# One remainder by 512 bytes for TensorE's large operands, and five moves in the written order of VectorE, TensorE and ScalarE

## The chip, the cores and the metric

The kernel runs on one core of one Trainium2 chip. The metric is the device time of one execution in microseconds (us), the median of several. A core has a matrix engine (TensorE, PE in the profile; its weight loads are the rows PEld), three elementwise engines (VectorE or DVE, ScalarE or ACT, GpSimd or POOL), a queue engine (SyncE or SP) that issues most DMAs, an on-chip memory of 128 partitions (SBUF), and eight banks per partition in which matmuls accumulate (PSUM). Engines run their own lists of instructions in order and wait for each other by semaphores.

## The reference

Three layers on 3072 tokens (4 sequences of 768) of 512 features, all in float32:

```python
# attention: q, k, v of shape (4, 8, 768, 64); the first 4 keys and a window of 128 are kept
scores = q @ k.T / 8;  scores = where(keep, scores, -1e9)
a = exp(scores - max);  a = a / (sum(a) + 1e-9);  x = a @ v
# first MLP: w1, w2 (512, 1024), w3 (1024, 1024), w_out (1024, 512)
x = ((x @ w1) * (x @ w2)) @ w3 @ w_out
# experts: each token goes to one of 8, chosen by its logits
logits = x @ w_gate + modality_bias[modality_id]
e = argmax(logits);  gate = softmax(logits)[e]
out = gate * (relu(x @ W1[e]) @ W2[e])          # W1 (8, 512, 1024), W2 (8, 1024, 512)
```

## The kernel before, in words

**Precision and the large products.** Every large product is made of three matmuls. Each operand is split into a high and a low part in the type float32r, and a product is hi x hi + hi x lo + lo x hi (`triple`, `triple_w`, lines 366 to 376). One operand of a matmul is loaded into the array first (stationary, 128 columns, the PEld rows), the other then streams through it (moving). While a matmul streams, the next weights are loaded. The families, with the names that this document uses:

| family | what | stationary | moving | columns | matmuls |
|---|---|---|---|---|---|
| fold | w3 @ w_out, once at the start | `w3T_even`, `w3T_odd` | `w12` | 512 | 192 |
| a, b | x @ w1 and x @ w2, rounds k = 0 to 7 per group | `w12` | `xT_w` | 384 | 1536 |
| x2 | (a * b) @ (w3 @ w_out), tiles j = 0 to 2 | `uT_w` | `w_fold` | 512 | 576 |
| h | expert rows @ W1, k = 0 to 7 per unit | `ew` | `uT_w` (as `xT_hi`, `xT_lo`) | 256 | 1152 |
| y | relu(h) @ W2, two tiles per unit | `uT_hi`, `uT_lo` | `ew` | 512 | 576 |

**Where the operands lie.** Buffers are laid out in the order of their `sb(...)` lines, some on top of each other in time. Every slice that a large matmul takes is 512 bytes, or a multiple, from the start of its buffer, so a buffer's remainder by 512 bytes is that of all its operands. It is 128 for `w12`, `w_fold`, `ew`, `uT_hi` and `uT_lo`; 96 for `xT_w`; 192 for `uT_w`, `w3T_even` and `w3T_odd`.

**Stages.** The fold comes first, with the first three tiles' attention between its pieces. A tile is 128 tokens; three make a group of 384. For each of eight groups g (the loop at line 1422 on TensorE, 1735 on ScalarE, 2377 on VectorE), TensorE runs a and b for g, and in between the attention of the next group's tiles ta, tb and tc: scores, the turning of the probabilities (`attn_probsT`), and values. Then x2 for g. The routing of group g - 1 runs inside: VectorE finds each token's expert, TensorE a rank by matmul (`route_rank`), GpSimd sends the rows to DRAM, sorted by expert. The eighth group has no attention beside it. Then come units of 256 rows of one expert: two written out (0 and 1), ten or so more in a loop, each h and then y. A table of units is worked out by some fifty small VectorE instructions (lines 2508 to 2626) beside units 0 and 1.

**The order around the change.** All orders are written by hand. After the turned probabilities, `take_probsT` on VectorE copies them masked, then the sinks' part (line 2141), for which the values wait (line 1159). `turn_q` and `turn_k` (lines 2052 and 2059) turn the next tile's queries and keys by 32x32 transposes; ScalarE then scales the queries (`scale_q`), and the scores wait for both. ScalarE takes x of a tile from PSUM (`take_x`), VectorE adds the other half (`sum_x`), SyncE stores it to DRAM and loads it back in another order, and ScalarE and VectorE split it into `xT_w` (`mlp_x`): the next group's first a waits for all three tiles. `take_k_sinks` copies the first four keys of a new sequence into six places. `first_expert` finds the fullest expert from a small `count` product in the seventh group. In unit 1, `turn_x` turns the rows that DMAs have brought, ScalarE takes the high part, and `unit_x` on VectorE the low part, for which h waits.

Of the kernel before, what the change touches and what calls it, by code (L numbers as in the profile page):

```python
# [13 lines left out]
F32 = mybir.dt.float32  # L14
# [8 lines left out]
P = 128  # L23
# [6 lines left out]
def build(nc, q, k, v, n_sink, window, w1, w2, w3, w_out, modality, w_gate, bias, ew1, ew2, out):  # L30
# [43 lines left out]
    with ctx:  # L74
# [12 lines left out]
        with ExitStack() as early:  # L87
# [28 lines left out]
            of_head = sb("of_head", [3 * SINKS * H, H], F32, early)  # L116
            x_out = sb("x_out", [P, DM], F32, early)
            with ExitStack() as startup:
                scratch = sb("scratch", [P, 12, P], F32, startup)
                bias_1 = sb("bias_1", [P, TILES, E], F32, startup)  # L120
                mod_raw = sb("mod_raw", [P, TILES, 2], I32, startup)
                mod_bit = sb("mod_bit", [P, TILES], I32, startup)
                mod_f = sb("mod_f", [P, TILES], F32, startup)
                mod_not = sb("mod_not", [P, TILES], F32, startup)
# [25 lines left out]
        x_in = sb("x_in", [P, 2, ROW])  # L150
        row_out = sb("row_out", [P, 2, ROW])

        with ExitStack() as startup:
# [15 lines left out]
        unread = sb("unread", [P, DM], BF16)  # L169
        gate_32 = sb("gate_32", [P, 32])  # L170
        gate_sb = sb("gate_sb", [P, KD, E])
        part_i = sb("part_i", [P, 2], I32)
        part_f = sb("part_f", [P, 2])
        ident = sb("ident", [P, P])
        before = sb("before", [P, P], BF16)
        ones = sb("ones", [P, P], BF16)
# [6 lines left out]
        token_no = sb("token_no", [P, TILES])  # L183
        bias_b = sb("bias_b", [P, 2, E])
        bias_t = sb("bias_t", [P, TILES, E])
# [909 lines left out]
        def _(pe):  # L1095
# [326 lines left out]
            for g in range(GROUPS - 1):  # L1422
# [16 lines left out]
                mlp_b(g, 5)  # L1439
                attn_probsT(tb)  # L1440
                if g > 0:
                    route_rank(g - 1)
                mlp_a(g, 6)
                mlp_half(g, 1, 6, (0, 1))
# [4 lines left out]
                mlp_b(g, 7)  # L1449
                mlp_x2(g, 0, 0, 1, 2, 3)  # L1450
                if g == GROUPS - 2:
                    count(first_full, GROUPS - 2)
                attn_probsT(tc)
                mlp_x2(g, 1, 0, 1)
                attn_values(tc)
                mlp_x2(g, 1, 2, 3)
                mlp_x2(g, 2, 0, 1, 2, 3)
# [81 lines left out]
        def _(act):  # L1539
# [16 lines left out]
            def scale_q(t):  # L1556
                act.wait_ge(qk_turned, t.turns + 2)
                act.activation(qT[:, :, :], qT[:, :, :], ACT.Copy, scale=SCALE).then_inc(q_ready, 1)

            def exps(t, g):  # L1560
# [174 lines left out]
            for g in range(GROUPS - 1):  # L1735
# [53 lines left out]
                logit(g, 1, 0)  # L1789
                mlp_x(tb)  # L1790
                logit(g, 2, 0)
                take_x(tc)
                logit(g, 3, 0)
                if g < GROUPS - 2:
                    scale_q(group_tile(g + 2, 0))
                mlp_x2(g, 1)
                logit(g, 0, 1)
                logit(g, 1, 1)
# [128 lines left out]
        def _(ve):  # L1927
# [137 lines left out]

            def take_k_sinks(t, b):

                if t.by_pe:
                    ve.wait_ge(right_empty, 2 * t.no + 1)
                else:  # L2070
                    ve.wait_ge(qk_turned, t.turns + 4)
                src = keys[:, 0, :, SEEN + SINKS:SEEN + 2 * SINKS]
                for par in range(2):
                    ve.tensor_copy(keys[:, par, :, 0:2 * SEEN].rearrange("p c (a n) -> p c a n", a=2)[:, :, :, 0:SINKS],
                                   src.unsqueeze(2).broadcast_to([P, PAIRS, 2, SINKS]))
                    o = ve.tensor_copy(keys[:, par, :, 2 * SEEN:2 * SEEN + SINKS], src)
                o.then_inc(k_sink_ready, 1)
# [247 lines left out]
            t = [Tile(n // QB, n % QB) for n in range(TILES)]  # L2325
            take_k_sinks(t[0], 0)
            tables()
# [49 lines left out]
            for g in range(GROUPS - 1):  # L2377
# [33 lines left out]
                if tb.i == 1:  # L2411
                    take_v_sinks(tb.b)
                turn_q(tc)
                mlp_u(g, 5)
                take_probsT(tb, 0)
                take_probsT(tb, 1)
                if g > 0:
                    take_rank(g - 1)
                turn_k(tc)
                mlp_u(g, 6)  # L2420
# [8 lines left out]
                sum_x(tb)  # L2429
                mlp_x(ta)  # L2430
                if g == GROUPS - 2:
                    first_expert()
                take_probsT(tc, 0)
                take_probsT(tc, 1)
                after = group_tile(g + 2, 0) if g < GROUPS - 2 else None
# [4 lines left out]
                if after:  # L2440
                    turn_k(after)
                if after and after.i == 0:
                    take_k_sinks(after, after.b)
                logit(g, 4, 0)
# [116 lines left out]
            op(ve.tensor_tensor(slot_b[:, :, :], slot_a[:, :, :], inner(base, by_unit), ALU.mult))  # L2561
            op(ve.tensor_reduce(f[1], slot_a[:, :, :], AX.X, ALU.add))
            done()
            op(ve.tensor_reduce(f[0], slot_b[:, :, :], AX.X, ALU.add))
# [6 lines left out]
            op(ve.tensor_scalar(rows_i[:, 0, :], f[0], float(PAD_ROW), None, ALU.add))  # L2571
            turn_x(1, 0)
            turn_x(1, 1)
            unit_x(1, 0)
            unit_x(1, 1)
            done()
# [144 lines left out]
```

## Time and profile before

| | us |
|---|---|
| median of 3 runs (877.99 to 878.91) | 878.01 |
| the profiled execution | 878.74 |
| its span, first to last instruction | 877.1 |
| busy PE, PEld | 854.4, 770.6 |
| busy DVE, ACT, POOL | 660.2, 448.8, 363.2 |

The profile is that of one execution. A row of a timeline gives an instruction's start and length; matmuls are pipelined and the ends of their rows are modelled, so the length of a matmul's row is longer than the time from one start to the next, and a PE that is busy all the time is not a PE at its peak. How fast a run of matmuls goes is therefore read from starts. Idle time is put down to the engine whose semaphore came last. The stretches used are the fold (to about 83 us), the groups (some 65 us each, to 540), the last group (to 594), and the units from there on.

### The profile page before, as it was taken

What the parts mean: (1) busy time and instruction counts of PE and PEld (TensorE: products, weight loads), DVE (VectorE), ACT (ScalarE), POOL (GpSimd) and SP (SyncE); (2) the same over time, 40 slices, a digit from 0 to 9 for tenths busy, and PEclk for the clock granted to TensorE, in tenths of its full rate; (3) what the DMA queues carried; (4) which work ended last, traced back from release to release, by engine and by line L of the source; (5) the groups of instructions that cost most, each with busy time, mean ns of one, the idle gap of its engine ahead of it and who ended that gap; (6) DMA issues with size and microseconds to landing.
All of it is one profiled execution on the core that took longest, in us unless ns stands there. A gap on an engine that the chain in (4) does not pass through costs nothing.

```text
span 877.1 us, 21594 instructions
## 1 busy us (share of the span) xinstructions
PE 854.4 (97%) x7372; PEld 770.6 (88%) x7372; DVE 660.2 (75%) x1428; ACT 448.8 (51%) x1135; POOL 363.2 (41%) x433
## 2 busy tenths in 40 slices
PE   7999999999999999999999999999999999999996
PEld 6788998988998988998988988989899999999994
DVE  6777777886887887888887884447877777777774
ACT  3455445645645736645636635343355555555555
POOL 2451237657647757648658657321100000000001
PEclk9999999999999999999999999999999999999999
DMA  8644723234234224234224222062471113511111
GB/s 234 200 141 161 253 85 116 91 94 132 62 99 128 89 99 131 62 106 121 85 94 127 65 94 86 13 228 61 146 241 48 48 48 96 191 48 48 48 49 37
DMA packets 100935, 94.38 MB, mean 108 GB/s; under 512 B 52078, under 2 KB 75120, under 8 KB 100848
## 3 DMA queue, kind: packets, MB, share of 16 engines
q1 hardware_dynamic: 95648, 79.33, 30.3%
q0 software_dynamic: 4192, 13.66, 4.2%
q8 instruction: 50, 0.82, 0.4%
q10 hardware_dynamic: 1008, 0.27, 0.1%
q14 instruction: 37, 0.30, 0.1%
HBM read 67.73 MB, written 25.58 MB: 106 GB/s over the span
## 4 chain that ended last, share of the span: by engine, by line
PE 57%; DVE 18%; issue 8%; POOL 7%; ACT 6%; SPq 2%; DMA 2%; POOLq 0%; DVEq 0%; ACTq 0%
ACT scores L1567 4%; PE misc L369 3%; PE misc L370 3%; PE misc L368 3%; PE acc_a L374 3%; PE acc_a L376 3%; PE acc_a L375 3%; PE acc_b L374 3%; PE acc_b L376 3%; PE acc_b L375 3%; POOL padding L994 2%; PE attn L368 2%; POOL product_a L994 2%; PE attn L370 2%; PE attn L369 2%
## 5 line engine op out<-in xcount | busy, mean ns | idle before, releaser
L1066 POOL DMA_INDIRECT out<-row_out,ids_i x24 | 25.4, 1058 | 221.0 <-DVE row_out L2301 209.4
L942 POOL TENSOR_TENSOR scores<-scores,row_inv 128x256 f32<-128x256 f32 x96 | 65.1, 699 | 112.2 <-DVE row_inv L2121 112.2
L1541 ACT ACTIVATE ew<-raw_e 128x1024 fp32r (+1 forms) x92 | 93.3, 1051 | 12.4 <-issue 10.8
L374 PE MATMUL acc_a<-xT_w,w 128*128 128x384 f32 x256 | 88.4, 345 | 1.6 <-issue 1.3
L374 PE MATMUL acc_b<-xT_w,w 128*128 128x384 f32 x256 | 88.1, 344 | 0.7 <-DVE ab L2173 0.4
L376 PE MATMUL acc_a<-xT_w,w 128*128 128x384 f32 x256 | 86.2, 337 | 0.0
L376 PE MATMUL acc_b<-xT_w,w 128*128 128x384 f32 x256 | 86.2, 337 | 0.0
L375 PE MATMUL acc_b<-xT_w,w 128*128 128x384 f32 x256 | 86.2, 337 | 0.0
L375 PE MATMUL acc_a<-xT_w,w 128*128 128x384 f32 x256 | 86.2, 337 | 0.0
L1567 ACT ACTIVATE scores<-scores,neg_max 128x132 f32<-128x132 f32 x192 | 75.1, 393 | 15.2 <-DVE neg_max L2111 15.2
L1541 ACT ACTIVATE uT_w<-ab 128x384 fp32r<-128x384 f32 x64 | 33.2, 519 | 84.7 <-DVE ab L2173 84.7
L994 POOL TENSOR_TENSOR product_a<-row_out,gate_rows 128x512 f32<-128x512 f32 x42 | 54.6, 1300 | 37.2 <-ACT row_out L1541 35.9
L2283 DVE TENSOR_TENSOR ew<-raw_e,ew 128x1024 fp32r<-128x1024 f32 x48 | 55.8, 1220 | 17.4 <-ACT ew L1541 17.4
L1637 ACT ACTIVATE product_a<-product_a 128x512 f32<-128x512 f32 x63 | 39.5, 626 | 37.9 <-POOL product_a L994 37.9
L2289 DVE TENSOR_TENSOR ew<-raw_e,ew 128x1024 fp32r<-128x1024 f32 x44 | 53.5, 1219 | 4.2 <-ACT ew L1541 4.1
L994 POOL TENSOR_TENSOR padding<-row_out,gate_rows 128x512 f32<-128x512 f32 x42 | 55.1, 1313 | 0.0
L374 PEld LDWEIGHTS acc_a<-xT_w,w 128*128 128x128 f32 x256 | 48.2, 188 | 6.6 <-issue 6.3
L374 PEld LDWEIGHTS acc_b<-xT_w,w 128*128 128x128 f32 x256 | 48.3, 189 | 4.3 <-issue 2.0
L2178 DVE TENSOR_TENSOR uT_w<-ab,uT_w 128x384 fp32r<-128x384 f32 x48 | 39.8, 830 | 16.0 <-ACT uT_w L1541 15.6
L375 PEld LDWEIGHTS acc_a<-xT_w,w 128*128 128x128 f32 x256 | 48.3, 189 | 0.0
L375 PEld LDWEIGHTS acc_b<-xT_w,w 128*128 128x128 f32 x256 | 48.3, 189 | 0.0
L376 PEld LDWEIGHTS acc_a<-xT_w,w 128*128 128x128 f32 x256 | 48.2, 188 | 0.0
(407 smaller groups left out, 2960.1 us busy)
## 6 DMA issues: line engine op xcount, KB each, us to landing
raw_e<-in_moe_w SPq DMA_DIRECT2D x24, 512.0 KB, 8.1
raw<-in_moe_w SPq DMA_DIRECT2D x16, 512.0 KB, 5.7
gate_rows<-gate_T SPq DMA_DIRECT2D x30, 256.0 KB, 4.3
v_nat<-in_v SPq DMA_DIRECT2D x24, 256.0 KB, 3.2
x_mid<-x_out SPq DMA_DIRECT2D x24, 256.0 KB, 2.1
x_in<-x_mid SPq DMA_DIRECT2D x24, 256.0 KB, 2.6
x_in<-routed SPq DMA_DIRECT2D x96, 64.0 KB, 1.9
q_nat<-in_q SPq DMA_DIRECT2D x80, 64.0 KB, 2.2
```

The costliest lines, as they stand in the source:

```text
L368: pe.matmul(o, hiT, hi, start=start, stop=False, skip_group_check=True)
L369: pe.matmul(o, hiT, lo, start=False, stop=False, skip_group_check=True)
L370: return pe.matmul(o, loT, hi, start=False, stop=stop, skip_group_check=True)
L374: pe.matmul(o, w_hi, x_hi, start=start, stop=False, skip_group_check=True)
L375: pe.matmul(o, w_hi, x_lo, start=False, stop=False, skip_group_check=True)
L376: return pe.matmul(o, w_lo, x_hi, start=False, stop=stop, skip_group_check=True)
L942: pool.tensor_tensor(p, p, row_inv[:, at].unsqueeze(2).broadcast_to([P, 4, HALF]), ALU.mult).then_inc(probs_normal, 1)
L994: pool.tensor_tensor(products[n % 2], rows_out[j][:, 0:DM], gate_homes[slot_of[e]], ALU.mult).then_inc(product_done, 1)
L1541: return act.activation(o, i, ACT.Copy)
L1567: act.activation(p, p, ACT.Exp, bias=neg_max[:, h:h + 1], accum_out=row_sum[:, h:h + 1]).then_inc(exp_done, 1)
L2283: ve.tensor_tensor(ew[:, 1, at], raw_chunk(buf, 0, c), ew[:, 0, at].bitcast(F32), ALU.subtract).then_inc(e1_lo, 1)
L2289: ve.tensor_tensor(ew[:, 3, at], raw_chunk(buf, 1, c), ew[:, 2, at].bitcast(F32), ALU.subtract).then_inc(e2_lo, 1)
```

## The change

Two things are done. First, the layout: 32 bytes (`to_row_512`) are put in front of `xT_w`, and three small buffers of 448 bytes together (`before`, `gate_32`, `bias_b`) are moved from behind the large ones to in front of `uT_w` and its neighbours. The remainders by 512 become 128 for `xT_w`, `uT_w`, `w3T_even` and `w3T_odd` too. `ident`, the moving operand of TensorE's transposes, goes from 32 to 352. No instruction changes by it.

Second, five pieces of work are moved: on VectorE `turn_q` of the third tile behind the second tile's turned probabilities and the rank; on TensorE the rank products behind the seventh round of a; on ScalarE `take_x` of the third tile before a logit, and with it the key sinks from VectorE to ScalarE, as six copies in place of four; in the seventh group the count and the first expert, with two pieces of x2; and in the table `turn_x` and `unit_x` of unit 1 upwards.

```diff
             x_out = sb("x_out", [P, DM], F32, early)
+            sb("to_row_512", [P, 8], F32, early)
...
         row_out = sb("row_out", [P, 2, ROW])
+        before = sb("before", [P, P], BF16)
+        gate_32 = sb("gate_32", [P, 32])
+        bias_b = sb("bias_b", [P, 2, E])
...
# TensorE, the loop over groups
                 attn_probsT(tb)
+                mlp_a(g, 6)
                 if g > 0:
                     route_rank(g - 1)
-                mlp_a(g, 6)
...
-                mlp_x2(g, 0, 0, 1, 2, 3)
-                if g == GROUPS - 2:
+                if g < GROUPS - 2:
+                    mlp_x2(g, 0, 0, 1, 2, 3)
+                    attn_probsT(tc)
+                    mlp_x2(g, 1, 0, 1)
+                    attn_values(tc)
+                    mlp_x2(g, 1, 2, 3)
+                else:
+                    mlp_x2(g, 0, 0, 1, 2)
                     count(first_full, GROUPS - 2)
-                attn_probsT(tc)
-                mlp_x2(g, 1, 0, 1)
-                attn_values(tc)
-                mlp_x2(g, 1, 2, 3)
+                    attn_probsT(tc)
+                    mlp_x2(g, 0, 3)
+                    mlp_x2(g, 1, 0)
+                    attn_values(tc)
+                    mlp_x2(g, 1, 1, 2, 3)
                 mlp_x2(g, 2, 0, 1, 2, 3)
...
# ScalarE
+            def take_k_sinks(t):
+                act.wait_ge(qk_turned, t.turns + 4)
+                src = keys[:, 0, :, SEEN + SINKS:SEEN + 2 * SINKS]
+                for par in range(2):
+                    for block in range(3):
+                        o = copy(keys[:, par, :, block * SEEN:block * SEEN + SINKS], src)
+                o.then_inc(k_sink_ready, 1)
...
                 mlp_x(tb)
+                take_x(tc)
                 logit(g, 2, 0)
-                take_x(tc)
                 logit(g, 3, 0)
...
                 mlp_x2(g, 1)
+                if after and after.i == 0:
+                    take_k_sinks(after)
...
# VectorE, the loop over groups
-                turn_q(tc)
                 mlp_u(g, 5)
                 take_probsT(tb, 0)
                 take_probsT(tb, 1)
                 if g > 0:
                     take_rank(g - 1)
-                turn_k(tc)
+                turn_qk(tc)
                 mlp_u(g, 6)
...
+                take_probsT(tc, 0)
+                take_probsT(tc, 1)
                 if g == GROUPS - 2:
                     first_expert()
-                take_probsT(tc, 0)
-                take_probsT(tc, 1)
...
-                if after and after.i == 0:
-                    take_k_sinks(after, after.b)
...
# VectorE, the table beside units 0 and 1
             op(ve.tensor_reduce(f[1], slot_a[:, :, :], AX.X, ALU.add))
+            turn_x(1, 0)
+            turn_x(1, 1)
+            unit_x(1, 0)
+            unit_x(1, 1)
             done()
...
             op(ve.tensor_scalar(rows_i[:, 0, :], f[0], float(PAD_ROW), None, ALU.add))
-            turn_x(1, 0)
-            turn_x(1, 1)
-            unit_x(1, 0)
-            unit_x(1, 1)
             done()
```

How the written orders stand now, at three places. The first is VectorE in a group in which the routing of the group before runs along; the rows show the second tile's turned probabilities (`own_probsT`, `before_probsT`), their sinks (`sink_probsT`), the rank (`place`), the third tile's queries and keys (`qT`, `keys`), and the products u of rounds 5 and 6 (`ab`). Before:

```order
L2087 TENSOR_TENSOR v_sink<-v_sink_raw,v_sink 32x512
L2052 STREAM_TRANSPOSE qT<-q_nat 128x2x4x32 x2
L2173 TENSOR_TENSOR ab<-acc_b,ab 128x384
L2132 TENSOR_TENSOR own_probsT<-left,own_T 128x512
L2133 TENSOR_TENSOR before_probsT<-left,before_T 128x512
L2132 TENSOR_TENSOR own_probsT<-right,own_T 128x512
L2133 TENSOR_TENSOR before_probsT<-right,before_T 128x512
L2138 CAST sink_probsT<-attn 96x128
L2141 TENSOR_TENSOR sink_probsT<-attn,sink_probsT 32x128
L2229 TENSOR_TENSOR place<-misc,region_of 128x24
L2059 STREAM_TRANSPOSE keys<-k_nat 128x2x4x2x16 x2
L2173 TENSOR_TENSOR ab<-acc_b,ab 128x384
```

And now, in the same group:

```order
L2104 TENSOR_TENSOR v_sink<-v_sink_raw,v_sink 32x512
L2190 TENSOR_TENSOR ab<-acc_b,ab 128x384
L2149 TENSOR_TENSOR own_probsT<-left,own_T 128x512
L2150 TENSOR_TENSOR before_probsT<-left,before_T 128x512
L2149 TENSOR_TENSOR own_probsT<-right,own_T 128x512
L2150 TENSOR_TENSOR before_probsT<-right,before_T 128x512
L2155 CAST sink_probsT<-attn 96x128
L2158 TENSOR_TENSOR sink_probsT<-attn,sink_probsT 32x128
L2246 TENSOR_TENSOR place<-misc,region_of 128x24
L2072 STREAM_TRANSPOSE qT<-q_nat 128x2x4x32 x2
L2079 STREAM_TRANSPOSE keys<-k_nat 128x2x4x2x16 x2
L2190 TENSOR_TENSOR ab<-acc_b,ab 128x384
```

The two transposes of the queries went from in front of u of round 5 to behind the rank, where the keys' two follow at once.

The second place is VectorE in the table of units; `x_turned` and `uT_w` are the rows of unit 1, `slot_a`, `slot_b`, `slot_f` and `job` parts of the table. Before:

```order
L2561 TENSOR_TENSOR slot_b<-slot_a,job 1x352
L2562 TENSOR_REDUCE slot_f<-slot_a 1x22
L2564 TENSOR_REDUCE slot_f<-slot_b 1x22
L2565 SCALAR_TENSOR_TENSOR slot_f<-slot_no,slot_f 1x22
L2567 TENSOR_TENSOR slot_f<-slot_f 1x22
L2568 TENSOR_TENSOR slot_b<-slot_a,job 1x352
L2570 TENSOR_REDUCE slot_f<-slot_b 1x22
L2571 TENSOR_SCALAR rows_i<-slot_f 1x22
L2259 STREAM_TRANSPOSE x_turned<-x_in 128x4x128 x2
L2265 TENSOR_TENSOR uT_w<-x_turned,uT_w 128x4x128 x2
```

And now:

```order
L2575 TENSOR_TENSOR slot_b<-slot_a,job 1x352
L2576 TENSOR_REDUCE slot_f<-slot_a 1x22
L2276 STREAM_TRANSPOSE x_turned<-x_in 128x4x128 x2
L2282 TENSOR_TENSOR uT_w<-x_turned,uT_w 128x4x128 x2
L2582 TENSOR_REDUCE slot_f<-slot_b 1x22
L2583 SCALAR_TENSOR_TENSOR slot_f<-slot_no,slot_f 1x22
```

The four instructions on unit 1's rows stand six table instructions earlier.

The third place is ScalarE at the end of a group before a new sequence: logits (`product_a`, `padding`), x of the third tile (`x_out`), its queries' scaling (`qT`), x2's second tile (`row_out`), and the rows' high part (`xT_w`). Before:

```order
L1541 ACTIVATE xT_w<-x_in 128x4x128
L1637 ACTIVATE product_a,logit_raw<-product_a 128x512
L1541 ACTIVATE x_out<-attn 128x512
L1637 ACTIVATE padding,logit_raw<-padding 128x512
L1558 ACTIVATE qT<-qT 128x512
L1541 ACTIVATE row_out<-acc_b 128x512
L1637 ACTIVATE product_a,logit_raw<-product_a 128x512
```

And now:

```order
L1549 ACTIVATE xT_w<-x_in 128x4x128
L1549 ACTIVATE x_out<-attn 128x512
L1654 ACTIVATE product_a,logit_raw<-product_a 128x512
L1654 ACTIVATE padding,logit_raw<-padding 128x512
L1566 ACTIVATE qT<-qT 128x512
L1549 ACTIVATE row_out<-acc_b 128x512
L1549 ACTIVATE keys<-keys 128x4x4 x6
L1654 ACTIVATE product_a,logit_raw<-product_a 128x512
```

x of the third tile comes one logit earlier, and the six copies of the key sinks stand behind x2's second tile.

## Rows read from the trace of the kernel before

**Rows 1.** By stretch: one group, ten units. Busy us (instructions), PEclk, DMA share, GB/s.

```profile
280.00:344.50 64.50, 63.87 (x652) 58.08 (x645) 51.58 (x123) 36.21 (x116) 43.18 (x49) 1.00 0.33 102
642.30:864.60 222.30, 222.30 (x1441) 203.06 (x1439) 171.81 (x250) 122.47 (x185) 22.39 (x21) 1.00 0.27 79
```

**Rows 2.** Groups of PE's rows by line and shape, busy us, mean ns.

```profile
L376 PE MATMUL acc_a<-xT_w,w 128*128 128x384 f32 x256 | 86.2, 337 | 0.0
...
L370 PE MATMUL misc<-ew,uT_lo 128*128 128x512 f32 x96 | 37.4, 390 | 0.0
...
L370 PE MATMUL acc_a<-w_fold,uT_w 128*128 128x512 f32 x72 | 28.5, 395 | 0.0
...
L370 PE MATMUL acc_a<-w,w3T_even 128*128 128x512 f32 x32 | 12.7, 396 | 0.0
```

**Rows 3.** PE in order of time: start us, length us, row.

```profile
284.70 0.34 PE L374 MATMUL acc_a<-xT_w,w 128*128 128x384 f32 x1
...
288.86 0.34 PE L374 MATMUL acc_a<-xT_w,w 128*128 128x384 f32 x1
...
574.34 0.40 PE L368 MATMUL acc_a<-w_fold,uT_w 128*128 128x512 f32 x1
...
579.94 0.39 PE L368 MATMUL acc_b<-w_fold,uT_w 128*128 128x512 f32 x1
...
625.98 0.28 PE L374 MATMUL s_even<-uT_w,ew 128*128 128x256 f32 x1
...
631.42 0.39 PE L368 MATMUL attn<-ew,uT_hi 128*128 128x512 f32 x1
...
636.89 0.39 PE L368 MATMUL misc<-ew,uT_hi 128*128 128x512 f32 x1
...
642.33 0.28 PE L374 MATMUL s_even<-uT_w,ew 128*128 128x256 f32 x1
...
653.64 0.40 PE L368 MATMUL attn<-ew,uT_hi 128*128 128x512 f32 x1
```

**Rows 4.** Who PE and PEld waited for: us in total, times, longest.

```profile
PE attn L1161 <- DVE sink_probsT L2141: 2.8, 7, 0.6
PE s_even L374 <- DVE uT_w L2265: 1.6, 1, 1.6
PE acc_a L374 <- issue: 1.3, 3, 0.6
...
PEld misc L1299 <- issue: 1.2, 5, 0.3
```

**Rows 5.** The second group, second to third tile, in order of time.

```profile
180.98 1.09 DVE L2052 STREAM_TRANSPOSE qT<-q_nat 128x256 f32<-128x256 f32 x2
...
185.07 0.28 DVE L2141 TENSOR_TENSOR sink_probsT<-attn,sink_probsT 32x128 fp32r<-32x128 f32 x1
...
185.50 0.63 PE L1161 MATMUL attn<-sink_probsT,v_sink 96*128 96x128 f32 x4 [0.62 <-DVE sink_probsT L2141]
...
187.56 0.39 PE L1130 MATMUL s_even<-keys,qT 32*64 32x200 f32 x2
```

**Rows 6.** The first group's end, VectorE and ScalarE, in order of time.

```profile
143.03 0.98 DVE L2074 COPY keys<-keys 128x32 f32<-128x32 f32 x1
...
144.01 0.63 ACT L1637 ACTIVATE product_a<-product_a 128x512 f32<-128x512 f32 x1 [1.21 <-POOL product_a L994]
144.55 0.18 ACT L1637 ACTIVATION_READ_ACCUMULATOR product_a<-product_a 128x1 f32 x1
```

**Rows 7.** Units 0 and 1: the table, the rows' DMA and its landing (600 to 620).

```profile
614.46 0.50 DVE L2562 TENSOR_REDUCE slot_f<-slot_a 1x22 f32<-1x352 f32 x1
...
616.77 2.04 DVE L2259 STREAM_TRANSPOSE x_turned<-x_in 128x512 f32<-128x512 f32 x2
...
612.83 0.36 ACTq L1863 DMA_DIRECT2D x_in<-routed  x1
...
x_in<-routed ACTq DMA_DIRECT2D x1, 1.0 KB, 2.4
```

More of the change, by code:

```diff
@@ L169, in build @@
         unread = sb("unread", [P, DM], BF16)
-        gate_32 = sb("gate_32", [P, 32])
         gate_sb = sb("gate_sb", [P, KD, E])
@@ L174, in build @@
         ident = sb("ident", [P, P])
-        before = sb("before", [P, P], BF16)
         ones = sb("ones", [P, P], BF16)
@@ L183, in build @@
         token_no = sb("token_no", [P, TILES])
-        bias_b = sb("bias_b", [P, 2, E])
         bias_t = sb("bias_t", [P, TILES, E])
@@ L1790, in _ @@
                 mlp_x(tb)
+                take_x(tc)
                 logit(g, 2, 0)
-                take_x(tc)
                 logit(g, 3, 0)
-                if g < GROUPS - 2:
-                    scale_q(group_tile(g + 2, 0))
+                after = group_tile(g + 2, 0) if g < GROUPS - 2 else None
+                if after:
+                    scale_q(after)
                 mlp_x2(g, 1)
+                if after and after.i == 0:
+                    take_k_sinks(after)
                 logit(g, 0, 1)
@@ L2064, in turn_qk, with take_k_sinks @@
                 turn_k(t)
[L2066 to L2071, printed above, removed]
+            def take_k_sinks(t):
+                ve.wait_ge(right_empty, 2 * t.no + 1)
                 src = keys[:, 0, :, SEEN + SINKS:SEEN + 2 * SINKS]
@@ L2325, in _ @@
             t = [Tile(n // QB, n % QB) for n in range(TILES)]
-            take_k_sinks(t[0], 0)
+            take_k_sinks(t[0])
             tables()
```

## The prediction

> **What bounds the kernel now.** I read three views, in this order. First the busy time by stretch [rows 1]: TensorE is busy 63.9 of 64.5 us in a typical group of three tiles and 222.3 of 222.3 us in ten expert units, both at granted clock 1.00, the level of 2.4 GHz. VectorE has 51.6 of 64.5 us in the group. So nearly everything hangs on how fast TensorE gets through its matmuls, and busy says nothing of that, because the rows' ends are modelled.
>
> Second, therefore, the starts of TensorE's rows where nothing interrupts it [rows 3]. 24 matmuls of 512 columns from `uT_w` and `w_fold` take 579.94 - 574.34 = 5.60 us, 233.3 ns each. 24 of the same shape from `uT_hi` and `ew` take 642.33 - 636.89 = 5.44 us, 226.7 ns each. 24 of 384 columns (`w`, `xT_w`) take 288.86 - 284.70 = 4.16 us, 173.3 each. 96 of 256 columns (`ew`, `uT_w`) take 653.64 - 642.33 = 11.31 us, 117.8 each; but 48 of the very same kind, one unit earlier, take 631.42 - 625.98 = 5.44 us, 113.3 each. At 2.4 GHz the columns alone are 213.3, 160.0 and 106.7 ns. So the pair whose two operands already have one remainder by 512 (128 and 128) pays 1/16 over its columns; 192 against 128 pays 1/10.7; 128 against 96 pays 1/12; 128 against 192 pays either 1/9.6 or 1/16.
>
> Third, who TensorE waits for [rows 4]: 2.8 us in 7 waits for the sink part of the turned probabilities, 1.6 us once for the second unit's rows, 1.3 us in 3 waits at the start of a group, and 1.2 us of weight loads held at the rank products.
>
> **The change part by part: the layout.** No instruction is added by it; `xT_w` moves by 32 bytes and `uT_w`, `w3T_even`, `w3T_odd` by 448, so that all five families have remainder 128. I take it that a family at 128 and 128 pays 1/16, as y, the one that stands so already, does.
> - x2 and fold, 576 and 192 matmuls: 768 x (233.3 - 226.7) = 5.1 us. Same shape, same moving remainder, and after the change the same remainders as the row that it is compared with. x2 shows 395 ns a row and the fold 396, y 390 over all its units [rows 2].
> - a and b, 6 x 256 = 1536 matmuls [rows 2]: 160.0 x 17/16 = 170.0, so 1536 x 3.3 = 5.1 us. No row shows 384 columns at equal remainders. Bounds: nothing gained (the excess is the shape's own, 173.3), or the columns bare, 13.3 x 1536 = 20 us; a loss is bounded by 1/9.6, the worst rate of the trace: 176.7, 5.2 us lost. I take 1/16, which two shapes of [rows 3] have in common.
> - h, 96 in each of the ten units from the third on: 960 x (117.8 - 113.3) = 4.3 us. Bounds: nothing, since one layout shows both rates and the rate may hang on how the stretch is entered (the fast unit came out of a wait, the slow ones straight from y); and the 4.3 us. I take 4.3, since y, entered both ways, averages 5 ns under x2 over all twelve units [rows 2].
>
> Sum 14.5 us. Not all of it is kept. In the fold the waits for weights and for the splits take some back: I keep half of its 1.3 us. In three groups VectorE's chain, not TensorE, sets the start of the third tile's scores (next part); the 96 matmuls of four rounds before it save 0.3 us each time for nothing, 1.0 us. 0.2 us of the first unit end in a wait. Kept: 12.7 us.
>
> TensorE's transposes read `ident` at 352 instead of 32. Their rate may move either way, by no more than the spread of the families above, 1/9.6 against 1/16 of 128 columns: 2 ns, under 1 us for some 340. I take nothing.
>
> The Trainium skill speaks against all of this: "TensorE: Matmul & The Clock Gate", section "Step-by-step: what each phase is for", gives TensorE two independent read ports, so that loading the next weights takes no read bandwidth from the running matmul, and "SBUF — State Buffer", section "Who interferes with whom", says that TensorE never waits for anyone's SBUF access. The trace disagrees on the speed: 233.3 against 226.7 ns for one shape at one clock. By that rule the sum would be that of the moves alone.
>
> **The moves.** *turn_q of the third tile* goes behind the second tile's turned probabilities on VectorE. In the group of [rows 5] it holds VectorE from 180.98 on for 1.0 us (the row's 1.09 overlaps the next); the sink row that TensorE waits for ends at 185.35, and the wait shows as 0.62 us at 185.50. Without turn_q ahead of it the chain ends at 184.35, and the values start as much sooner. Now turn_q and turn_k (as long again) stand between that and the third tile's scores: 184.35 + 0.1 (rank) + 2 x 1.0 + 0.1 = 186.55; the values take 187.56 - 185.50 = 2.06 us and end at 186.5. So the scores start at 186.6 instead of 187.56, 0.95 us sooner, and turn_k is what would be late next. I count three of the 7 waits as of the longest kind (0.6); the other four share the 1.0 us that is left. In three of them TensorE itself decides after the move: 0.25 us, and 0.25 of the waits at the rank products (1.2 us in 5 [rows 4]), which now stand behind a's seventh round with their inputs long ready, 0.5 together. That is 3 x 0.95 + 3 x 0.5 = 4.3 us. Bounds: 0 (turn_k simply takes the wait over) and 6 x 0.95 = 5.7 us. Queued behind the two turns is the product u of round 6; b of round 7 wants it only after the scores and a further round, over 3 us later. take_rank waits for a product that TensorE now issues one round of a (2.1 us) later, still 2 us before VectorE gets there.
>
> *take_x of the third tile, and the key sinks on ScalarE* (three groups). The sinks are four copies on VectorE, the first alone 0.98 us in the group of [rows 6], in front of the split of the third tile's rows, for which the next group's first product waits. ScalarE waits 1.21 us there for GpSimd [rows 6], and that hides the six copies. An ACTIVATE of 512 columns takes 0.63 us and the smallest ScalarE row 0.18, so they cost 1.1 to 3.8 us; I take 1.3, near the small one, as 16 columns are nearer to 1 than to 512. If they took 3.8, they would be 2.6 us longer than their cover, and the logits and the row split behind them in ScalarE's queue would be late by it. take_x comes one logit earlier, 0.8 us, which the store and reload behind it pass on. Of the 1.3 us of waits [rows 4] I take 1.2, the last group's included.
>
> *First expert and count in the seventh group.* The five small VectorE instructions leave the path to the last probabilities: the seventh of the 7 waits, 0.3 us.
>
> *turn_x of the second unit* moves up past six table instructions. It would start when VectorE is through the row at 614.46 (0.5 us), or when its rows land: the last DMA is issued from 612.83 and lands 2.4 us later, 615.2 [rows 7]. Instead of 616.77: 1.5 us sooner. TensorE waited 1.6 us [rows 4], and y ends 0.2 us sooner. Gain 1.4 us. The table comes no later, since the order alone changes.
>
> Moves: 4.3 + 1.2 + 0.3 + 1.4 = 7.2 us.
>
> **The sum.** 12.7 + 7.2 = 19.9 us off the profiled execution's own 878.74 us gives 858.8; the runs' median lies 0.7 below it, so I forecast **858 us**.
>
> **The rivals.**
> - *A family doesn't follow.* Either h keeps its slow rate, or a and b keep their 416 cycles: 4.3 or 5.1 us less, 863 us. For it: h's two rates in one layout, no equal pair of 384 columns. Against: 1/16 in both shapes that run well. Chance 0.20.
> - *The read ports don't meet at all*, and y is faster than x2 for another reason (its operands were written by other engines, say). Then the layout gives nothing and the moves 7.2: 871 us. Against: the fold has its own operands and shows 396 ns, as x2 does. The two pages of the Trainium skill named above would have it so. Chance 0.07.
> - *The new order moves the wait instead of removing it*: turn_k, now 1.9 us behind the sink product, holds the scores in all six groups, and faster matmuls only meet it sooner. The 4.3 us shrink to about 1, and 1 us more of the layout is lost: 862 us. Chance 0.10.
> - *Slower*: at equal remainders the weight load and the running matmul ask for the same place in step, and the load no longer hides. Price: the rates of [rows 3] bound a mild form, all of a, b, x2 and fold at 1/9.6: 1536 x 3.4 + 768 x 2.2 = 6.9 us, just what the moves give, 878 us. The change turns slower from 7.2 us / 2304 = 3.1 ns a matmul; at twice that it ends at 885 us. Against: y at equal remainders is the fastest of its shape. Chance 0.03.
>
> **How the numbers follow.** The forecast has 0.60, with its own range of 855 to 862. Adding the first and third rival reaches 0.90 by 864; half way to 871 for mixtures of them gives 854 to 867. A measurement of this kernel can tell about 0.2%, 1.8 us. Only the slower rival and a mild form of it lie above 876: faster 0.95, same 0.02, slower 0.03.
>
> **What would show it.** In the profile after: 512-column pairs all at 226 to 227 ns, a and b at 170, h at 113.3 in every unit, so units 21.8 us apart instead of 22.2. The wait for the sink product at L1161's place gone or under 1 us in all; no new wait of over 0.2 us before the third tile's scores. The second unit's first h within 0.5 us of the end of y. Wrong: any family unchanged, above all a and b at 173.3, or a wait at the scores named after turn_k.

## The result, and the profile after

The changed kernel takes 873.95 us (median of 5 runs, 873.25 to 874.46) against 878.91 us for the kernel before on the same chip (877.99 to 879.83): ratio 0.9944, interval 0.9933 to 0.9955. That is 5.0 us faster where 19.9 were forecast, and 7 us above the range. The profiled execution took 873.25 us, its span is 871.6.

The same two stretches as in [rows 1], one group and ten units, shifted to where they now lie; columns as there:

```profile
276.50:341.00 64.50, 64.01 (x644) 57.80 (x636) 51.76 (x123) 35.95 (x114) 42.97 (x49) 1.00 0.34 102
634.90:857.20 222.30, 222.30 (x1433) 203.69 (x1432) 171.36 (x250) 120.50 (x183) 21.21 (x20) 1.00 0.27 81
```

TensorE is as busy as before at the same granted clock 1.00 (the level of 2.4 GHz), so busy time tells nothing again. The starts do; PE in order of time (start, length), answering to [rows 3]:

```profile
280.86 0.33 PE L375 MATMUL acc_a<-xT_w,w 128*128 128x384 f32 x1
...
285.02 0.33 PE L375 MATMUL acc_a<-xT_w,w 128*128 128x384 f32 x1
...
567.34 0.39 PE L369 MATMUL acc_a<-w_fold,uT_w 128*128 128x512 f32 x1
...
572.82 0.39 PE L369 MATMUL acc_b<-w_fold,uT_w 128*128 128x512 f32 x1
...
629.47 0.39 PE L369 MATMUL misc<-ew,uT_hi 128*128 128x512 f32 x1
...
634.91 0.28 PE L375 MATMUL s_even<-uT_w,ew 128*128 128x256 f32 x1
...
646.42 0.40 PE L369 MATMUL attn<-ew,uT_hi 128*128 128x512 f32 x1
```

24 matmuls of x2 take 5.48 us, 228.3 ns each (233.3 before; 226.7 in the first group's third tile, where nothing but x2 goes before). 24 of y take 5.44, 226.7 as before. 24 of a and b take 4.16, 173.3: nothing gained. 96 of h take 11.51, 119.9 in place of 117.8: slower. The waits that answer to [rows 4]:

```profile
PE attn L1162 <- DVE sink_probsT L2158: 1.4, 4, 0.3
PE acc_a L375 <- issue: 0.8, 1, 0.8
...
PE acc_b L375 <- DVE ab L2190: 0.4, 1, 0.4
...
PE s_odd L375 <- DVE uT_lo L2288: 0.3, 1, 0.3
```

The wait for the sinks fell from 2.8 us in 7 to 1.4 in 4; that for unit 1's rows is gone, and a smaller one, for a low part of h, stands in the same unit. The place of [rows 5], now VectorE and TensorE in order of time:

```profile
182.17 0.28 DVE L2158 TENSOR_TENSOR sink_probsT<-attn,sink_probsT 32x128 fp32r<-32x128 f32 x1
...
182.59 1.10 DVE L2072 STREAM_TRANSPOSE qT<-q_nat 128x256 f32<-128x256 f32 x2
183.54 1.11 DVE L2079 STREAM_TRANSPOSE keys<-k_nat 128x256 f32<-128x256 f32 x2
...
182.60 0.63 PE L1162 MATMUL attn<-sink_probsT,v_sink 96*128 96x128 f32 x4 [0.34 <-DVE sink_probsT L2158]
...
184.75 0.39 PE L1131 MATMUL s_even<-keys,qT 32*64 32x200 f32 x2
```

The scores follow the values at once, and the keys are turned by 184.65: turn_k is not late. What each stage gained or lost against the kernel before, from the starts in the traces, one execution of each kernel (us; the last two columns are the first two experiments; the rows are rounded one by one):

| stage | changed | layout alone | moves alone |
|---|---|---|---|
| to the first fold matmul | -0.1 | +1.4 | 0.0 |
| fold | -1.3 | -1.3 | -0.3 |
| groups, a, b and attention | -2.5 | +1.8 | -5.3 |
| x2, eight times | -2.7 | -2.5 | -0.2 |
| last x2 of a group to the next a | -0.8 | +0.9 | -0.6 |
| units 0 and 1 | -0.1 | +0.3 | -0.5 |
| units 2 to 11 | +1.9 | +2.1 | +0.3 |
| sum | -5.5 | +2.8 | -6.5 |

### The profile page after: what moved, and what is told of

It reads as the page before. It is cut to its first block, busy times and chain, and to the rows that moved or that the text cites. A ratio compares the mean times of both kernels' runs of the same rounds, so it can differ in the third digit from the quotient of the medians.

```text
span 871.6 us, 21600 instructions
## 1 busy us (share of the span) xinstructions
PE 851.8 (98%) x7372; PEld 771.8 (89%) x7372; DVE 651.5 (75%) x1416; ACT 450.6 (52%) x1153; POOL 362.0 (42%) x433
## 4 chain that ended last, share of the span: by engine, by line
PE 77%; DVE 9%; issue 4%; POOL 3%; ACT 3%; DMA 2%; SPq 1%; POOLq 0%; ACTq 0%; DVEq 0%
PE acc_a L375 5%; PE acc_b L375 5%; PE acc_a L377 5%; PE acc_b L377 5%; PE acc_b L376 5%; PE acc_a L376 5%; PE misc L371 4%; PE misc L370 4%; PE misc L369 4%; PE s_even L1131 2%; PE attn L369 2%; PE attn L370 2%; PE attn L371 2%; PE attn L1175 2%; PE acc_b L369 2%
## 5 line engine op out<-in xcount | busy, mean ns | idle before, releaser
L375 PEld LDWEIGHTS acc_a<-xT_w,w 128*128 128x128 f32 x256 | 48.2, 188 | 5.7 <-issue 5.6
L1654 ACT ACTIVATE padding<-padding 128x512 f32<-128x512 f32 x63 | 39.5, 628 | 16.7 <-POOL padding L995 16.5
L376 PEld LDWEIGHTS acc_a<-xT_w,w 128*128 128x128 f32 x256 | 48.1, 188 | 0.0
```

Of the source, the lines that this page charges most:

```text
L375: pe.matmul(o, w_hi, x_hi, start=start, stop=False, skip_group_check=True)
L376: pe.matmul(o, w_hi, x_lo, start=False, stop=False, skip_group_check=True)
L1654: act.activation(p, p, ACT.Copy, accum_out=logit_raw[:, j, e:e + 1]).then_inc(logit_act, 1)
```

## The experiments

**The two halves.** The layout alone is the kernel before with the `sb` lines of the diff; the moves alone are the changed kernel without them. The experiments ran on several chips, on which the kernel before took 878.77 to 879.15 us. Where the medians of two kernels differ by less than some 2 us, their intervals meet or overlap.

> The kernel before with the layout alone: xT_w 32 bytes on, uT_w and w3T 448 bytes on, no instruction moved. Theory A (read from the two traces): equal remainders cost 32 columns a matmul in every shape, so x2 and fold gain 6.6 ns each, a and b gain nothing, h in the ten loop units loses 2.3 ns and in unit 1 6.6 ns. Worked out from the stages of the changed kernel: fold -1.3, x2 8 x -0.3 = -2.7, h +0.35 +0.65 +10 x 0.2 = +3.0, sum -1.0 us: about 1.0 us faster than before, ratio 0.999. Theory B (the layout also shifts VectorE's collisions with GpSimd and the waits around the values, so the two parts of the change do not add): then this one lies 2 us or more from there, at -3 or at +1.

> The changed kernel with the old layout: only the five moves. Theory A: what is left of the 5.5 us after the layout's 1.0, so 4.5 us faster than before (ratio 0.995), with the groups 2.4, the group starts 0.8 and unit 1's rows 1.7 less some 0.6 given back. h at 117.8 ns in the loop units, x2 at 233.3. Theory B (the parts do not add): 2 us or less faster, or 6 or more. The prediction on record had 7.2 us for the moves.

Layout alone: 879.57 us, ratio 1.0008 (0.9999 to 1.0017), 0.4 us slower than before; the interval takes in 1, so no gain is seen, and no sure loss. Moves alone: 874.14 us, ratio 0.9951 (0.9938 to 0.9965), 5.0 us faster. The rates of the matmuls are theory A's in both, -1.3, -2.5 and +2.1 in the table. In the medians the two parts add: 0.4 us slower and 5.0 faster make 4.6 faster, and 5.0 was measured. So theory B, that they do not add, is not borne out. But the layout alone lies 1.4 us from theory A's gain of 1.0, and in its trace it costs 1.8 us in the groups, which theory A has nothing for; that is taken up below. The two traces exaggerate: the layout's was taken 2.0 us above its median (a wait for a DMA before the first fold matmul, 7.5 us in place of 6.3, makes most of the +1.4 in the first row), the moves' 1.9 us under its own. The wait for the sinks is untouched by the layout and all but gone with the moves. Layout alone, who PE waited for:

```profile
PE attn L1162 <- DVE sink_probsT L2142: 2.8, 7, 0.6
```

Moves alone:

```profile
PE acc_b L374 <- DVE ab L2189: 0.5, 1, 0.5
PE attn L1161 <- DVE sink_probsT L2157: 0.4, 1, 0.4
```

**The rate against the shift of the two operands.** Blocks of matmuls behind the last unit, nothing else running:

```diff
+            flat = uT_w[:, :, :, :].rearrange("p a k n -> p a (k n)")
+            def rates(bank, n, shift, first):
+                for j in range(18):
+                    w = first + 128 * (j % 4)
+                    x = first + shift + n * (j % 2)
+                    pe.matmul(bank[:, 0:n], flat[:, 1, w:w + 128], flat[:, 0, x:x + n],
+                              start=j == 0, stop=j == 17, skip_group_check=True)
```

> The changed kernel with 144 blocks of 18 matmuls added behind the last unit, on TensorE alone: the stationary operand in the second half of uT_w, the moving one in its first half, shifted against it by 0, 32, ... 480 bytes, for 512, 384 and 256 columns; upwards, downwards, and upwards with the stationary at remainder 0 in place of 128. Only the added blocks are read; the kernel's own part is not timed. Theory A (remainder difference sets the rate): at shift 0 all three passes give 226.7, 173.3 and 120.0 ns a matmul; at +448 (the old x2) 233.3, at +480 (the old a and b) 173.3, at +64 (the old h) 117.8 or 113.3; the third pass equals the first. Rival B (the rate belongs to the shape and to what the other engines do, not to the remainders): every shift of a shape gives the same rate, 226.7, 173 and one of 113 to 120. Rival C (absolute addresses count, not the difference): the third pass differs from the first by over 2 ns at the same shift. If downwards differs from upwards by over 2 ns, the rate depends on how a stretch is entered.

Nanoseconds per matmul from the fifth start to the last of a block, by the shift in bytes (moving minus stationary), upwards / downwards:

| shift | 512 columns | 384 | 256 |
|---|---|---|---|
| 0 | 227.0 / 227.0 | 173.3 / 175.1 | 119.2 / 119.5 |
| 32 | 233.1 / 233.2 | 173.3 / 176.8 | 117.6 / 116.5 |
| 64 | 228.9 / 229.1 | 173.3 / 173.3 | 117.8 / 113.4 |
| 96 | 233.8 / 233.8 | 176.8 / 176.5 | 119.5 / 119.9 |
| 128 | 233.6 / 233.0 | 176.2 / 176.2 | 118.3 / 118.5 |
| 160 | 234.4 / 234.5 | 173.2 / 173.2 | 118.8 / 117.5 |
| 192 | 233.2 / 233.5 | 174.5 / 173.3 | 117.8 / 113.4 |
| 224 | 233.2 / 233.2 | 174.3 / 174.0 | 118.2 / 118.2 |

(The very first block, 512 columns at 0, gave 350.9: it came behind 3.9 us of idle TensorE, and from 870.6 to 873.2 us the granted clock was 0.50, the level of 1.2 GHz. The third pass stands in its place.) From 256 on the upward columns repeat within 0.3 ns, but for 384 columns at 256 (174.2 against 173.3 at 0), so the period is 256 bytes and not 512; with the stationary operand at remainder 0 in place of 128 they repeat too. Rivals B and C fall. Shift 0 is the best for 512 columns, no better than 64 or 160 for 384, and among the worst for 256. At 2.4 GHz the shift-0 times are 544, 416 (420 downwards) and 286 to 288 cycles: about 32 more than the columns in every shape, not 1/16 of them. Some of it as the timeline has it, each row one stretch of a block (start, length, form, count; the length less that of one row, by the count less one, is the step): 512 columns at 0, 32 and 64 bytes, 384 at 0, 256 at 0 and at 64 upwards, and 256 at 64 downwards (the row at 1167.32).

```profile
1174.10 3.35 PE L1551 MATMUL left<-uT_w 128*128 128x512 f32 x14
...
1178.21 3.43 PE L1551 MATMUL left<-uT_w 128*128 128x512 f32 x14
...
1182.40 3.60 PE L1551 MATMUL left<-uT_w 128*128 128x512 f32 x15
...
1240.82 2.76 PE L1551 MATMUL right<-uT_w 128*128 128x384 f32 x15
...
1290.83 1.95 PE L1551 MATMUL s_even<-uT_w 128*128 128x256 f32 x15
...
1295.10 2.05 PE L1551 MATMUL s_even<-uT_w 128*128 128x256 f32 x16
...
1167.32 1.86 PE L1551 MATMUL s_even<-uT_w 128*128 128x256 f32 x15
```

With 0.28 us for one, the last two are 1.77 / 15 = 118 ns and 1.58 / 14 = 113 ns: one shift, two steps, by what went before. 384 columns at 32 differ too by the way of entering, 173.3 and 176.8.

**How a stretch of h is entered.**

> The changed kernel with blocks of matmuls added behind the last unit, as in the run before; only they are read. First the shift in steps of 8 bytes from 0 to 248, for 512, 384 and 256 columns, 18 matmuls each. Then 24 times: 24 matmuls of 512 columns at shift 0 (as y), one matmul of E columns (E = none, 32, 64, 96, 128, 160, 192, 224, 288, 320, 384, 448), and 48 of 256 columns (as h) at shift 64 (first twelve) or 192. Theory A (a stretch of h locks into one of two steps, 113.4 or 117.8 ns, by the offset in time at which it is entered): with no entry matmul 117.8 at both shifts, as in the loop's units; with some of the eleven entries 113.4 through all 48, with others 117.8. Rival (the slow step belongs to whatever precedes, a stretch of y or of longer matmuls, and not to the offset): 117.8 behind every entry. For the fine steps theory A expects 512 columns at 544 cycles at 0, 549 at 64, 560 between, with no step under 544; the rival says that 32-byte steps skipped the good ones, and some step gives 530 or less.

At shift 64, with no entry matmul and behind 64, 128, 288, 320, 384 and 448 columns: 117.8 ns through all 48. Behind 32, 96, 160, 192 and 224: 113.4. At shift 192 other entries lock into the fast step (64, 96, 288, 384, 448). The rival falls, and theory A holds as far as this goes: the entry decides, and the step is then kept. That it is the moment of entry and not something else in the added matmul is argued and not shown apart. Three stretches, one after the other (48 matmuls as h behind nothing, behind 32 columns, behind 64):

```profile
1189.00 5.82 PE L1551 MATMUL s_even<-uT_w 128*128 128x256 f32 x48
1194.66 5.64 PE L1551 MATMUL left<-uT_w 128*128 128x512 f32 x24
1200.14 0.18 PE L1551 MATMUL s_odd<-uT_w 128*128 128x32 f32 x1
1200.16 5.69 PE L1551 MATMUL s_even<-uT_w 128*128 128x256 f32 x48
1205.69 5.63 PE L1551 MATMUL left<-uT_w 128*128 128x512 f32 x24
...
1211.18 5.90 PE L1551 MATMUL s_even<-uT_w 128*128 128x256 f32 x48
1216.93 5.64 PE L1551 MATMUL left<-uT_w 128*128 128x512 f32 x24
```

From start to next start 5.66, 5.53 and 5.75 us; the first step behind the 32 columns takes 0.2 us, and the stretch still wins. In steps of 8 bytes 512 columns stay at 544 cycles at 0 and 549 at 64, and 555 to 572 elsewhere: no better shift was skipped.

**Remainders chosen from the table.** h back to 64, x2, fold and y at 0, a and b at 64:

```diff
-            sb("to_row_512", [P, 8], F32, early)
+            sb("to_row_64", [P, 24], F32, early)
         sb("early_home", [P, 8, KD * F])
+        sb("past_row", [P, 16])
+            sb("before_uT_hi", [P, 48], F32, last)
+            sb("before_w3T", [P, 48], F32, startup)
-        sb("middle_home", [P, 8 * CH])
+        sb("middle_home", [P, 8 * CH + 48])
```

> The changed kernel with remainders chosen from the measured table: by 256 bytes w_fold and uT_w at 192, ew, uT_hi, w12 and w3T at 128, xT_w at 192. So x2, fold and y keep difference 0 (226.7 ns), h gets back 64 (117.8 instead of 120.0), a and b go from 0 to 64 (173.3, both ways of entering). No instruction moves. Theory A (the rate follows the difference by 256 bytes, whatever the buffer): x2 and fold as in the changed kernel, h 2.2 ns a matmul faster in ten units (2.1 us) and 0.5 us in the first two, so 2.7 us faster than the changed kernel: 871.2 us, ratio 0.991 to before. Rival B (by 512 bytes, or by absolute place: uT_hi now at 384 against ew at 128): y falls to 233 ns, 576 x 6.6 = 3.8 us lost, and the kernel is 1 us slower than the changed one. Rival C (collisions of VectorE and GpSimd decide): over 1 us from 871.2 with the rates as theory A says.

872.07 us, ratio 0.9926 (0.9912 to 0.9939): 1.9 us faster than the changed kernel, 0.9 above theory A's 871.2; the intervals of the two kernels still overlap a little. The rates stand clear of that: ten units of 22.23 us in place of 22.42. y kept its 226.7 ns with `uT_hi` at 384 and `ew` at 128 by 512, so rival B falls and the period of 256 holds in the kernel too. One unit's h and the y behind it:

```profile
680.94 0.28 PE L378 MATMUL s_even<-uT_w,ew 128*128 128x256 f32 x1
...
692.25 0.40 PE L372 MATMUL attn<-ew,uT_hi 128*128 128x512 f32 x1
```

11.31 us for 96, 117.8 each.

**An entry matmul in the kernel.**

```diff
                         pe.wait_ge(e1_lo, splits_before(u) + c + 1)
+                    if k == 0 and c == 0 and not (isinstance(u, int) and u == 0):
+                        pe.matmul(left[:, 0:192], ew1_hi[:, 0, 0:P], ew1_hi[:, 0, 0:192],
+                                  start=True, stop=True, skip_group_check=True)
```

> The run with tuned remainders, and ahead of each unit's first h matmul (from unit 1 on) one more matmul of 192 columns into an unused bank; its result is not read. Theory A (h locks into one of two steps by the moment at which its stretch is entered, as the added blocks showed): h at 113.4 ns in place of 117.8 in units 1 to 11, 96 x 4.4 = 0.42 us a unit less, 0.08 us for the added matmul, so 11 x 0.34 = 3.7 us faster than the run with tuned remainders: 868.4 us, ratio 0.988 to before. Rival (what comes between in the real kernel, a wait each time a bank is handed over, throws h back to 117.8): 0.9 us slower than that run, 873.

> The same with an added matmul of 32 columns. Theory A: the blocks had the fast step behind 32, 96, 160, 192 and 224 columns at this shift, so again 113.4 ns and 868.4 us. If only one of the two entries locks, the moment of entry decides more finely than the blocks showed; if neither does, the rival of the run with 192 columns holds.

868.63 us (ratio 0.9883, 0.9866 to 0.9901) and 869.53 (0.9895, 0.9879 to 0.9912). With 192 columns h runs at 113.4 ns in nine of the ten loop units, and at 117.8 in unit 3, which a wait for rows precedes; with 32 in all ten. Unit 1 starts at 117.8 in both. The rival, that the waits between banks throw h back, falls. The loop units are 21.90 us apart in both traces; the 0.9 us between the two medians lie inside their intervals.

**VectorE's long row.** In the changed kernel, three groups, the low part of round 2's product lasts 2.4 us (0.55 where nothing meets it). The fourth group, VectorE and GpSimd:

```profile
294.19 2.40 DVE L2195 TENSOR_TENSOR uT_w<-ab,uT_w 128x384 fp32r<-128x384 f32 x1 [1.04 <-ACT uT_w L1549]
...
294.00 1.28 POOL L995 TENSOR_TENSOR padding<-row_third,gate_rows 128x512 f32<-128x512 f32 x1
295.23 0.61 POOL L934 COPY keys<-keys 128x512 f32<-128x512 f32 x1
```

The same place with the moves alone:

```profile
296.08 1.50 DVE L2194 TENSOR_TENSOR uT_w<-ab,uT_w 128x384 fp32r<-128x384 f32 x1 [1.05 <-ACT uT_w L1548]
...
295.87 1.29 POOL L994 TENSOR_TENSOR padding<-row_third,gate_rows 128x512 f32<-128x512 f32 x1
297.09 0.96 POOL L933 COPY keys<-keys 128x512 f32<-128x512 f32 x1
```

VectorE stands behind GpSimd's product in both. By the ends of the rows, VectorE then goes first with the moves alone, and GpSimd's copy takes 0.96; in the changed kernel the copy goes first, and VectorE ends 0.9 us later. Over all traces with the old order of this row, three groups each: 21 of 21 such rows last 2.4 us in the seven kernels with a new layout, 5 of 9 in the three with the old one (two before, one with the moves alone, two in the run further below with turn_q put back). The Trainium skill ("SBUF — State Buffer", section "Who interferes with whom") says that a VectorE instruction with two inputs in SBUF contends with a GpSimd instruction that reads SBUF, and that the pair of ports that the two share is an exclusive lock. This row is of that kind, and the rows agree: it outlasts the product in both traces. They add that the one that waits can be passed over by the other's next instruction. The experiment moves that row on VectorE:

```diff
                 mlp_u(g, 2)
-                mlp_uT(g, 2)
                 sum_x(ta)
                 mask_scores(tb, 0)
+                mlp_uT(g, 2)
```

> The changed kernel with one piece of VectorE's work moved: the low part of round 2's product (mlp_uT(g, 2)) goes behind the sum of x and the second tile's first mask. Theory A (collision: in three groups of the changed kernel this row lasts 2.4 us in place of 0.55, begun while GpSimd multiplies rows, and it holds up round 3's product and the chain to the values): the row falls to under 1.5 us in all groups, TensorE's waits for VectorE at round 4 (0.57, 0.28, 0.29 us) go and those for the sinks (0.50 us each) shrink: 1.0 to 1.5 us faster than the changed kernel, 872.7 us. Rival (the collision is only passed on to the next VectorE row that meets GpSimd, or the rows are long but covered): within 0.5 us of 873.95.

871.80 us, ratio 0.9920 (0.9906 to 0.9935), 2.15 us faster than the changed kernel; the row is 0.55 us in all groups:

```profile
297.83 0.55 DVE L2195 TENSOR_TENSOR uT_w<-ab,uT_w 128x384 fp32r<-128x384 f32 x1
```

No wait of TensorE for the sinks is left among its seven largest, where the least is 0.3 us. Theory A holds, with more gain than it gave. The edit also puts the sum of x and a mask earlier in every group, which could have been the gain; the traces speak against it. From a group's first a to its x2, the three groups with the long row take 42.1 us in place of 43.2 to 43.5, and the three without it are 0.2 to 0.4 us longer than they were. With the moves alone, the fourth and the sixth group have the row at 1.50 and take 42.0 to 42.1 as they are. The same edit on the moves alone:

> The five moves with the old layout, and round 2's split later on VectorE: against the changed kernel with the same move (871.8 us) it tells what the layout is worth where no long VectorE row lies between. Theory A (the layout's own rates: x2 and fold gain 3.9, h loses 2.9, a and b nothing): 1.0 us slower than that run, 872.8 us. Rival (the layout costs or gives something that the matmul rates don't show): 871 or less, or 874.5 or more.

872.39 us, ratio 0.9925 (0.9912 to 0.9939): 0.6 us slower than with the layout where theory A said 1.0. Between the two traces the groups differ by 0.5 us and x2, fold and h by the rates; single waits for rows and loads, 0.2 to 1.0 us, are as large as what is left over. The spans of the two traces are the same, 871.3, and the intervals overlap: the layout may give its rates here, or nothing.

**turn_q alone put back** on the moves alone, in front of round 5's product:

> The moves with the old layout, but turn_q of the third tile back in front of round 5's product. Theory A (turn_q is 1.0 us of the chain to the sinks in each of six groups, of which the old wait shows 0.4 to 0.8): the waits for the sinks are back at 0.4 to 0.8 us in six groups, 3.0 us slower than the moves alone, 877.1 us. Rival (turn_k in front of the scores takes the wait over, so turn_q's place is worth nothing): within 1 us of the moves alone, 874.

877.15 us, ratio 0.9982 (0.9972 to 0.9991), 3.0 us slower than the moves alone, as theory A said. In the two traces it is 5.1 us: five groups lose 0.4 to 0.8 each, and the sixth 2.0, where the row of the last section is 2.4 us long with turn_q put back and 1.5 without. Who PE waited for:

```profile
PE attn L1161 <- DVE sink_probsT L2157: 2.8, 6, 0.6
PE acc_b L374 <- DVE ab L2189: 1.3, 3, 0.5
```

**All of it together:** the chosen remainders, the entry of 192 columns, the later split.

> The run with tuned remainders and the entry of 192 columns, and round 2's split later on VectorE. If the two gains are apart (one on the units, one in the groups), 868.6 - 2.1 = 866.5 us, ratio 0.986 to before, with no VectorE split over 1.6 us and h at 113.4 ns in most units. Rival (TensorE, faster by the layout, meets other waits in the groups): 868 or more.

867.45 us, ratio 0.9870 (0.9855 to 0.9886): 11.4 us faster than before, 6.5 than the changed kernel. It lies between theory A's 866.5 and the rival's 868; the later split gave 1.2 of its 2.1 here, inside the intervals. One unit, from its entry matmul to the next one's:

```profile
678.75 0.25 PE L1336 MATMUL left<-ew 128*128 128x192 f32 x1
678.84 0.30 PE L378 MATMUL s_even<-uT_w,ew 128*128 128x256 f32 x1
...
689.75 0.39 PE L372 MATMUL attn<-ew,uT_hi 128*128 128x512 f32 x1
...
700.65 0.25 PE L1336 MATMUL left<-ew 128*128 128x192 f32 x1
```

21.90 us, where the changed kernel has 22.42 and the kernel before 22.23.

## Why the prediction was wrong

The sign and the bound engine were right, the moves were put 2.2 us too large, and the layout was wrong: 12.7 us forecast for it, 0.2 us (moves alone against the changed kernel) to 0.6 us (both with the later split) measured, and -0.4 where it stands alone, none of them clear of the intervals.

- **The step that failed** is "I take it that a family at 128 and 128 pays 1/16, as y". The 1/16 was read off 512 columns at shift 0 and off 256 columns at shift 64, and laid on 384 and 256 columns at shift 0. What the runs show at shift 0 is about 32 cycles for each of the three shapes: 1/16 of 512, 1/12 of 384, 1/8 of 256. The two rows of [rows 3] that agreed did so at two different shifts.
- **a and b**, 5.1 us forecast, 0 measured. 416 cycles, where they stood before, is the lowest step of the table for 384 columns. "No row shows 384 columns at equal remainders" was written, and the bound "nothing gained" was the answer.
- **h**, 4.3 us forecast, 2.0 lost in the loop's ten units and about 1 in units 0 and 1. The bounds were nothing and a gain: no loss was allowed, though a and b had been given one. Without the 4.3 and the 5.1 the sum would have been about 867, the end of the range; the loss in h and the shortfall of the moves took it out. The doubt written beside it, that one layout shows both rates and the entry may decide, was the right reading; it spoke for leaving h where it was.
- **x2 and fold** were right: 4.5 us forecast, 2.7 + 1.3 = 4.0 measured.
- **The read ports.** The second rival's 871 us came nearest to the time, but not by its mechanism. The Trainium skill ("TensorE: Matmul & The Clock Gate", section "Step-by-step: what each phase is for") has the two reads of TensorE independent, and the runs disagree: with the same instructions and nothing else running, 32 bytes of shift make 227.0 into 233.1 ns. Why is not settled.
- **The moves**, 7.2 us forecast, 5.0 in the medians and 6.5 in the trace. Putting turn_q back costs 3.0 us, against 4.3 forecast for it and the rank products: the 0.95 us counted for three of the six groups was too much, since none but the sixth loses that much in the traces. The group starts gave 0.6 to 0.8 of 1.2. Unit 1's rows came 1.7 us sooner, and 1.1 were given back (moves alone): 0.46 in a wait for h's low part, which now meets the table on VectorE, and 96 x 4.4 ns = 0.4, since h entered from a wait had run at 113.4 and, entered from y, runs at 117.8.
- **What no step had:** the long VectorE row. It took 1.1 us each in two groups of the changed kernel's trace that the moves alone did not pay, and taking it away gave 2.15 us with the new layout and 1.75 with the old, by medians whose intervals just meet. With a new layout it came 21 times of 21, with the old 5 of 9, in one execution of each kernel: this speaks for the layout, which changes no instruction, bringing it on, and no run shows by what. TensorE's pace and the places of the two engines' own operands are both possible.
- The rivals: "a family doesn't follow" was the true one, in both families at once and with a loss in h. It had been priced for one of them. Turn_k, the third rival, is not late: in the group of [rows 5] it ends at 184.65, before the scores start.

## What to carry to other kernels

Before two operands are given one remainder, measure the shape that is to run, at the shift that it will have: the cost of a shift is neither the same share nor the same sign for 256, 384 and 512 columns. A rate that appears at two values in one layout may depend on how the stretch is entered, and then a small matmul ahead of it can be worth more than a move of buffers: 3.4 us here, against 1.9 for the better places. Where VectorE and GpSimd rows meet, look for rows several times their usual length, since a gain worked out from the usual length hangs on them.

## What was not expected of the hardware

- The time of back-to-back matmuls with a weight load each depends on the difference of the operands' places by 256 bytes: 227.0 to 234.5 ns for 512 columns, 173.2 to 176.8 for 384, 113.4 to 120.0 for 256, all at granted clock 1.00.
- 256 columns at shift 64 or 192 have two steady steps, 113.4 and 117.8 ns, kept through the 96 matmuls of a unit and its bank changes; one small matmul ahead can choose between them.
- A VectorE row that waits for GpSimd can be passed over by GpSimd's next instruction: 2.40 us for a row of 0.55.
